# Splitting the product and sum steps of a kernel's first stage, reordering its loads, and storing its product in four pieces

### What does this kernel compute?

```python
# attention, per head
cum = cumsum(max(s, 0))
scores = q @ k.T / 8 + min(-(cum[i] - cum[j]), 0)     # causal
attn = softmax(scores) @ v
# first block (x: 2304 x 512)
h = ((x @ w1) * (x @ w2)) @ w3          # 512 -> 1024 -> 1024
x = h @ w_out                           # 1024 -> 512
# second block
h = x @ w_in                            # 512 -> 1024
y = layernorm(h * softmax(h)) * g_ln
out = y @ w_out2                        # 1024 -> 512
```

### What was edited?

For chunks 1 to 6 all eight high-by-high products now stand first, waiting for the high halves alone; the products with low halves follow and wait for the low halves. The running sums are in two pieces: `cum` after the low halves of chunk 2, the `rel` blocks after those of chunk 3. ScalarE's copy of the selectors moves to after chunk 3, its rounding of `rel` to after chunk 4, and the k residuals of pairs 0 and 1 on VectorE to after chunks 5 and 6. In SyncE's queue chunk 2 goes ahead of q and k of pair 0; k and q of pair 1 go between chunks 5 and 6; k and q of pair 2 and k of pair 3 are issued ahead of the loop over pairs. The product's store, one DMA of 2 MB from ScalarE's queue before, is four DMAs from SyncE's queue, interleaved with the first two loads of raw weights. No arithmetic is added or left out.

```diff
--- before.py
+++ after.py
@@ -58,7 +58,9 @@
 RT = PTOFF[NU] + P
 PTW = RT + P
 VALUES_AT = {2: (0, 1), 4: (2, 3), 6: (4, 5)}
-REL_AT, RELLO_AT = 2, 4
+SUMS_AT, REL_AT, RELLO_AT, SEL_AT = 2, 3, 4, 3
+KLO_AT = {5: 0, 6: 1}
+STORES = 4
 PREP = 5
 EARLY = 5
 CUM_STEPS = 4
@@ -262,7 +264,7 @@
                     src = w12[n]
                 elif n < NWA + NWO:
                     if n == NWA:
-                        e.wait_ge(w3o_stored, 16)
+                        e.wait_ge(w3o_stored, 16 * STORES)
                     m = n - NWA
                     src = w3o_dram[:, :, m * P:(m + 1) * P]
                 else:
@@ -288,36 +290,58 @@
             load_w0(0)
             e.dma_start(sp[:, :], s_in).then_inc(s_loaded, 16)
             load_w0(1)
+            load_w0(2)
             load_q(0)
             load_k(0, 0)
-            for c in range(2, FT):
+            for c in range(3, FT - 2):
+                load_w0(c)
+            load_k(1, 1)
+            e.wait_ge(prep_step, PREP)
+            load_q(1)
+            for c in range(FT - 2, FT):
                 load_w0(c)
             store_rel()
-            load_k(1, 1)
+            e.wait_ge(klo_ready, 1)
+            load_k(2, 0)
             e.wait_ge(rel_stored, 64)
             load_kb(0, 0)
-            load_v(0, 0)
-            load_v(1, 1)
+            load_kb(1, 1)
+            for p in range(2):
+                load_v(p, p)
+            e.wait_ge(prep_step, PREP * 2)
+            load_q(2)
+            e.wait_ge(klo_ready, 2)
+            load_k(3, 1)
             e.dma_start(g_sb[:, :, 0], g).then_inc(g_loaded, 16)
+
+            def store_w3o(n):
+
+                if n == 0:
+                    e.wait_ge(w3o_act, 4)
+                    e.wait_ge(w3o_dve, 4)
+                fs = slice(FT // STORES * n, FT // STORES * (n + 1))
+                e.dma_start(w3o_dram[:, fs, :], w3o_sb[:, fs, :]).then_inc(w3o_stored, 16)
+
+            store_w3o(0)
             for n in range(RAWS):
                 load_raw(n)
+                store_w3o(n + 1)
+            store_w3o(3)
+
             def load_pair(p, par, more=True):
 
-                if not isinstance(p, int) or p > 0:
-                    load_kb(p, par)
+                load_kb(p, par)
                 e.wait_ge(prep_step, PREP * (p + 1))
                 load_q(p + 1)
                 if more:
                     e.wait_ge(klo_ready, p + 1)
                     load_k(p + 2, par)
-                if not isinstance(p, int) or p >= 2:
-                    e.wait_ge(pv_all, p - 1)
-                    load_v(p, par)
-
-            for p in range(NWA):
+                e.wait_ge(pv_all, p - 1)
+                load_v(p, par)
+
+            for p in range(2, NWA):
                 load_pair(p, p % 2)
-                if p >= 2:
-                    load_raw(p)
+                load_raw(p)
             with e.Fori(NWA // 2, PAIRS // 2 - 1) as i:
                 for par in range(2):
                     load_pair(2 * i + par, par)
@@ -486,25 +510,34 @@
                         mm = e.matmul(ps[:, m, :], x[:, m * P:(m + 1) * P], y[:, F:F + DM], start=False, stop=False)
                 mm.then_inc(w0_used, 1)
 
-            def w0_chunk(c, par, stop):
+            def w0_product(m, par, x, y, stop):
+                return e.matmul(ps[:, m, :], x[:, par, m * P:(m + 1) * P], y[:, par, F:F + DM], start=False, stop=stop)
+
+            def w0_chunk(c, par):
+                e.wait_ge(w0_hi_ready, FIRST + c)
+                for m in range(FT):
+                    w0_product(m, par, w0_hi, w0_hi, False)
+                e.wait_ge(w0_lo_ready, FIRST + c)
+                for m in range(FT):
+                    w0_product(m, par, w0_hi, w0_lo, False)
+                    mm = w0_product(m, par, w0_lo, w0_hi, False)
+                mm.then_inc(w0_used, 1)
+
+            def w0_chunk_last(c, par):
                 e.wait_ge(w0_hi_ready, FIRST + c)
                 e.wait_ge(w0_lo_ready, FIRST + c)
                 for m in range(FT):
-                    for t, (x, y) in enumerate(((w0_hi, w0_hi), (w0_hi, w0_lo), (w0_lo, w0_hi))):
-                        mm = e.matmul(ps[:, m, :], x[:, par, m * P:(m + 1) * P], y[:, par, F:F + DM],
-                                      start=False, stop=stop and t == 2)
-                    if stop:
-                        mm.then_inc(w3o_mm, 1)
-                if not stop:
-                    mm.then_inc(w0_used, 1)
+                    w0_product(m, par, w0_hi, w0_hi, False)
+                    w0_product(m, par, w0_hi, w0_lo, False)
+                    w0_product(m, par, w0_lo, w0_hi, True).then_inc(w3o_mm, 1)
 
             w0_chunk0()
-            w0_chunk(1, 1, False)
+            w0_chunk(1, 1)
             with e.Fori(1, FT // 2 - 1) as i:
                 for par in range(2):
-                    w0_chunk(2 * i + par, par, False)
-            w0_chunk(FT - 2, 0, False)
-            w0_chunk(FT - 1, 1, True)
+                    w0_chunk(2 * i + par, par)
+            w0_chunk(FT - 2, 0)
+            w0_chunk_last(FT - 1, 1)
 
 
             def scores(p, i, par, u):
@@ -788,19 +821,17 @@
             w0_split(1, 0, 1)
             for c in range(2, FT):
                 w0_split(c, c // 2, c % 2)
-                if c == REL_AT:
+                if c == SEL_AT:
                     e.wait_ge(consts_ready, 1)
                     for par in range(2):
                         e.activation(qlo[par][64:KB, 0:1024 + P + TAIL], selq[64:KB, 0:1024 + P + TAIL], ACT.Copy)\
                             .then_inc(selq_copied, 1)
+                if c == RELLO_AT:
                     e.wait_ge(rel_ready, 1)
                     e.activation(rel_hi[:, :, :], rel[:, :, :], ACT.Copy).then_inc(relhi_ready, 1)
             for m in range(0, FT, 2):
                 e.wait_ge(w3o_mm, m + 1)
                 e.activation(w3o_sb[:, m, :], ps[:, m, :], ACT.Copy).then_inc(w3o_act, 1)
-            e.wait_ge(w3o_act, 4)
-            e.wait_ge(w3o_dve, 4)
-            e.dma_start(w3o_dram, w3o_sb[:, :, :]).then_inc(w3o_stored, 16)
 
             def exps(p, par, u):
                 e.wait_ge(nmax_ready[u], p + 1)
@@ -980,6 +1011,8 @@
                 for par in range(2):
                     link(e.memset(vv[par][TAIL:P, :, QT, :], 0.0))
                 link(e.tensor_tensor_scan(cum[:, :], sp[:, :], sp[:, :], 0.0, ALU.add, ALU.max))
+
+            def running_rows():
                 for t in range(NB):
                     last = min(P * (t + 1), S) - 1
                     ins = e.tensor_scalar(rel[:, t, :], cum[:, :], cum[:, last:last + 1], None, ALU.subtract)
@@ -1004,13 +1037,14 @@
                 e.wait_ge(w0_hi_ready, FIRST + c)
                 e.tensor_tensor(w0_lo[:, c % 2, :], w0_raw[:, c % 2, :], w0_hi[:, c % 2, :].bitcast(f32),
                                 ALU.subtract).then_inc(w0_lo_ready, 1)
-                if c == 1:
+                if c == SUMS_AT:
                     running_sums()
-                if c == 3:
-                    k_lo(0, 0)
+                if c == REL_AT:
+                    running_rows()
                 if c == RELLO_AT:
                     rel_split()
-            k_lo(1, 1)
+                if c in KLO_AT:
+                    k_lo(KLO_AT[c], KLO_AT[c])
             for m in range(1, FT, 2):
                 e.wait_ge(w3o_mm, m + 1)
                 e.tensor_copy(w3o_sb[:, m, :], ps[:, m, :]).then_inc(w3o_dve, 1)
```

### What does the profiler show before the change?

How to read it: one execution, slowest core, us unless ns; L and a number is a source line. 1 busy time by engine, 2 the same in 40 slices (tenths; PEclk the granted TensorE clock), 3 DMA queues, 4 the chain that set the end, 5 groups by cost and what they waited for, 6 DMA issues and landing times.

```text
span 777.6 us, 12915 instructions
## 1 busy us (share of the span) xinstructions
PE 755.7 (97%) x4902; PEld 671.3 (86%) x4902; DVE 388.7 (50%) x654; ACT 275.4 (35%) x607; POOL 173.7 (22%) x161
## 2 busy tenths in 40 slices
PE   8899899999999999999999999999899999999998
PEld 6687777777777999999999999999788888888886
DVE  5647677767776331221212302213886656656653
ACT  3426566565666322221222312213222232232222
POOL 5205868664350062000000000001730000000000
PEclk9999999999999999999999999999999999999999
DMA  7388787675642042000000000000100000000001
GB/s 226 122 238 240 191 200 204 167 180 127 153 126 71 1 141 77 1 1 0 0 0 0 0 0 0 0 1 1 54 1 28 13 27 27 13 27 27 13 27 40
DMA packets 25623, 53.79 MB, mean 69 GB/s; under 512 B 5120, under 2 KB 13312, under 8 KB 25472
## 3 DMA queue, kind: packets, MB, share of 16 engines
q1 hardware_dynamic: 25456, 51.37, 23.9%
q10 hardware_dynamic: 144, 2.10, 0.7%
HBM read 41.19 MB, written 7.55 MB: 63 GB/s over the span
## 4 chain that ended last, share of the span: by engine, by line
PE 74%; DVE 14%; ACT 6%; issue 4%; DMA 1%; SPq 0%; DVEq 0%; ACTq 0%
PE ps L636 26%; PE ps L751 13%; PE ps L726 12%; PE ps L697 12%; PE ps L494 4%; ACT prob L818 4%; DVE nmax L1028 4%; DVE kst L995 3%; DVE pT L1037 2%; PE ps L735 2%; PE ps L561 1%; DVE wb_lo L1114 1%; PE ps L593 1%; DMA w_raw<-w_out 1%; DVE rel L985 1%
## 5 line engine op out<-in xcount | busy, mean ns | idle before, releaser
L636 PE MATMUL ps<-x_hi,wa_hi 128*128 128x384 f32 x384 | 128.8, 335 | 0.0
L636 PE MATMUL ps<-x_hi,wa_lo 128*128 128x384 f32 x384 | 128.3, 334 | 0.0
L636 PE MATMUL ps<-x_lo,wa_hi 128*128 128x384 f32 x384 | 128.3, 334 | 0.0
L1062 DVE TENSOR_TENSOR ab<-a_sb,ps 128x384 f32<-128x384 f32 x48 | 26.6, 554 | 189.6 <-ACT a_sb L845 189.6
L818 ACT ACTIVATE prob<-ps,nmax 128x128 f32<-128x128 f32 (+2 forms) x144 | 79.6, 558 | 76.1 <-DVE nmax L1028 76.0
L636 PEld LDWEIGHTS ps<-x_hi,wa_hi 128*128 128x128 f32 x384 | 72.1, 188 | 0.2 <-issue 0.2
L636 PEld LDWEIGHTS ps<-x_lo,wa_hi 128*128 128x128 f32 x384 | 72.1, 188 | 0.0
L636 PEld LDWEIGHTS ps<-x_hi,wa_lo 128*128 128x128 f32 x384 | 72.1, 188 | 0.0
L845 ACT ACTIVATE a_sb<-ps 128x384 f32<-128x384 f32 x48 | 23.6, 492 | 129.3 <-PE ps L636 129.3
L1028 DVE TENSOR_REDUCE nmax<-ps 128x1 f32<-128x384 f32 (+4 forms) x112 | 66.9, 610 | 4.8 <-PE ps L534 1.4
L697 PE MATMUL ps<-ab_hi,wo_hi 128*128 128x384 f32 x192 | 64.3, 335 | 0.5 <-DVE ab_lo L1065 0.5
(11 more groups left out here) (133 smaller groups left out, 1496.0 us busy)
## 6 DMA issues: line engine op xcount, KB each, us to landing
qraw<-qT SPq DMA_DIRECT2D x32, 288.0 KB, 4.9
kraw<-kT SPq DMA_DIRECT2D x32, 288.0 KB, 4.5
kb<-kst SPq DMA_DIRECT2D x16, 288.0 KB
out<-osb SPq DMA_DIRECT2D x18, 256.0 KB, 2.0
vv<-v_main SPq DMA_DIRECT2D x16, 256.0 KB, 4.1
raw<-w SPq DMA_DIRECT2D x8, 512.0 KB, 6.6
w_raw<-w3T SPq DMA_DIRECT2D x7, 512.0 KB, 3.5
w_raw<-w_out SPq DMA_DIRECT2D x8, 256.0 KB, 4.7
```

What stands on the lines that cost most here:

```text
L636: mm = e.matmul(o, x[:, f, ws], y[:, k, :], start=(k == 0 and t == 0), stop=(k == KT - 1 and t == 2))
L1062: e.tensor_tensor(ab[:, f % 2, :], a_sb[:, f % 2, :], ps[:, 2 * (f % 2) + 1, 0:NT], ALU.mult)\
```

### How long did it take before?

| what | value |
|---|---|
| median of 3 runs (lowest to highest) | 777.85 us (776.14 to 778.98) |
| profiled execution, its time | 779.34 us |
| profiled execution, its span | 777.6 us |
| TensorE, busy share of the span | 97% |
| VectorE, ScalarE, GpSimd, busy share | 50%, 35%, 22% |
| first products of the stage end (chunk 0) | 11.8 us |
| last product of the first stage ends | 58.2 us |
| granted TensorE clock in 10 to 20 and 20 to 30 us | 0.83 in both |
| granted TensorE clock in 30 to 40 and 40 to 50 us | 1.00 in both |
| DMA share in 20 to 30 and 30 to 40 us | 0.35 and 0.31 |
| TensorE idle in 75 to 100 us | 3.5 us |

### Did it help?

The edit saved 1.2% of the run time.

The changed kernel takes 767.45 us (median of 4, 767.0 to 768.72) against 777.0 us before on the same chip (median of 4, 775.01 to 778.98). The ratio is 0.9883, 95% interval 0.9853 to 0.9913: 9.1 us faster (777.0 x 0.0117), between 6.8 and 11.4.

A forecast was written before the change was run, and what follows sets the result against it. The first stage should be bound by TensorE alone but VectorE interrupts it; gains of 6.5 us there and 4.0 us in the pairs, 10.5 us together, take 777.85 us to 767.3 us, range 762.5 to 772.5.

The forecast's parts named there:

- The stage's gain: First stage, chunks 1 to 7: ends about 7.1 us earlier without TensorE pauses, less 0.6 us, so 6.5 us.
- waits 4.5: First stage: TensorE waits for low halves twice, 4.5 us together, and the change removes these waits.
- a wait at chunk 4: First stage: a short wait may stay where low halves queue behind the rel blocks; 0.6 us taken off.
- still 5.99 us: Rel blocks keep their length; in the rival they stop TensorE at chunk 4, stores delay pairs, about 779 us; slower 0.02.
- The clock's term: First stage: granted clock 0.83 over 20 us after the gaps, against 1.00 later; without pauses about 2.6 us saved.
- the eight high products cover the low halves: First stage, each chunk: high products, about 1.9 us, run while the low halves are made, 1.68 us.
- VectorE's interruption: First stage: VectorE's five rel blocks, 5.99 us between low halves of chunks 1 and 2, make TensorE wait.
- The pair's gain: Pair 1 to pair 2: early load saves about 4.4 us of 16.7; queued stores may keep 0.4, so 4.0 us.
- pair 2's q arrive late by its load: Long pair interval: GpSimd starts pair 2's q at 72.32 us, after waiting 6.92 us for its load.
- the two terms: First stage's 6.5 us and the pairs' 4.0 us, claimed to add up to 10.5 us.
- everything behind depends on these stages in series: After first stage and pairs: all later work follows them, so the whole 10.5 us should reach the end.
- The sum, 10.5 us: Whole kernel: stage gain 6.5 us plus pair gain 4.0 us, taken from 777.85 us to give 767.3 us.

### Why was the prediction right, and where its reasons were not?

The forecast was 767.3 us; measured were 767.45 us. The main cause of the gain is that the first stage no longer interrupts TensorE, 8.2 us in the traces (58.2 to 49.9 us), together with pair 1's q and k copy being loaded before the stage ends. Without the second the first gained nothing: with the stage as changed and the queues behind it as before, the stage ended 7.1 us earlier and the kernel took 777.89 us, ratio 1.0005. That run also put the loads of pairs 2 and 3 and the store back; the wait it brought, 7.7 us, was for pair 1's k copy.

- **The stage's gain, forecast as 6.5 us (waits 4.5, clock 2.6, less 0.6 for a wait at chunk 4), was 8.2 us in the traces.** TensorE's two waits for low halves (4.5 us) went, and the clock, 0.83 in 10 to 30 us, is 1.00. The 0.6 us taken off for a wait at chunk 4 did not come: the five rel blocks were put down as "still 5.99 us" there, and took 2.42 us. The clock's term was too small: in the trace of before 16 products of the stage start about 0.43 us apart where the others start 0.23 us apart, which is 3.2 us (16 x 0.20). Two of the slow ones:

```profile
15.31 0.63 PE L494 MATMUL ps<-w_hi,w_lo 128*128 128x512 f32 x1
15.74 0.63 PE L494 MATMUL ps<-w_hi 128*128 128x512 f32 x1
```

- **What does it in the stage was named only in part.** The prediction had the eight high products cover the low halves. With that order undone in the changed kernel the stage ends 1.9 us later; with chunk 2's load put back behind q and k, 3.6 us later, which is still 4.6 us earlier than before. That load's line alone, in the kernel before, took 5.7 us off the stage and 3.3 us off the time (ratio 0.9957, 0.9930 to 0.9985). It was not in the sum at all. So the line alone, and the product order with the moved sums alone, each take off more than half of the 8.2 us, and they overlap (each figure is read from one trace); moving the sums by themselves was not tried. Moving the load ahead brings chunk 2 earlier and q and k later, so GpSimd works on them after the rel blocks and not over them: 2.23 us in place of 5.99, with the blocks where they had been.
- **One of the two waits was not VectorE's.** The prediction put both to VectorE's interruption. The first, 1.9 us, stands ahead of the rel blocks: it is for chunk 1, whose high halves ScalarE began only at 10.28 us, when their load had landed. With chunk 2's load ahead of q and k they began at 8.2 to 8.9 us in five traces, with it behind at 9.3 to 10.7 us in three.
- **That VectorE and GpSimd hold each other up was not seen.** The five blocks took 2.2 to 2.4 us in every kernel where GpSimd's work lay beside them for 0.4 us or not at all. Where it lay beside all of them they took 5.99 us (before) and 3.80 us (only the later loads and the store changed), and in the second case one of GpSimd's instructions was held up instead, 4.98 us in place of 2.4. The Trainium skill, page "SBUF — State Buffer", section "Who interferes with whom", says that VectorE in a two-port mode, which its tensor_scalar can enter, and GpSimd take one shared pair of ports, and that the later one waits for the whole instruction. The long cases agree with that rule: the instruction rsume, 0.17 us in most places, took 1.64 us where it began during a long GpSimd instruction, in the kernel before and with chunk 2's line alone, and ended within 0.1 us of it (81.08 and 81.05 us; 75.13 and 75.09 us). Not every overlap does: in the changed kernel it took 0.17 us at 69.81 us beside a GpSimd instruction from 69.66 to 69.96 us. A run that only delays GpSimd was not tried, so this cause is read from the overlaps.
- **The pair's gain, forecast as 4.0 us, was 4.4 us (16.66 to 12.22), for a reason next to the one given.** The prediction had pair 2's q arrive late by its load. It did, and TensorE waited 1.0 us for it; but the chain that ended last does not run through that wait. It runs through two VectorE instructions of pair 1 that were 3.2 us longer while GpSimd prepared pair 2 and, behind it, split raw weights, and then through TensorE's products at the lower clock (0.77 in 80 to 85 us). With chunk 2's line alone the first of the two was 1.1 us shorter, and so was the interval. With the stage as changed and the old queues, GpSimd had done both (until 75.39 us) before pair 1's two instructions began (77.56 us); they took 1.36 and 0.17 us, and the interval was 12.21 us although pair 2's q was still loaded from its old place.
- **That the two terms add was wrong.** Ratios to before: the stage with the old queues 1.0005 (0.9988 to 1.0022), the later loads and the store alone 0.9967 (0.9946 to 0.9988), both 0.9883 (0.9853 to 0.9913). Apart they give 0 and 2.6 us, together 9.1. With the stage alone changed, the 2 MB store of the product, which starts when the stage ends, was issued 1.0 us ahead of pair 1's k copy in place of 2.7 us behind it, the copy took 12.55 us to land, and TensorE waited 7.7 us for it, with the clock at 0.66 in 60 to 75 us. Where the copy is issued ahead of the store, that wait is absent: by 2.7 us with chunk 2's line alone (50.56 against 53.29 us), by 6.2 us with the store in one piece in the changed kernel (44.53 against 50.69 us). So the step "everything behind depends on these stages in series" left out a second path, the queue, that follows right behind the stage's end. The Trainium skill, page "DMA: Bandwidth & Descriptors", section "Issuing engines are not separate DMA queues", says that DMAs from several engines run on the same DMA engines and interleave. The case fits it: the store, issued by ScalarE, and the copy, issued by SyncE, were in flight together, and the DMA engines were busy for 0.99 of 50 to 60 us. What was not separated is how much of the 7.7 us is the store's: in that run pair 1's q was also ready late, at 61.6 us, which alone would have held TensorE about 3.6 us, and no run kept the old queue and only held the store back.
- **Why the time still fell into place.** The terms of the traces, 8.2 + 4.4 less 0.3 us lost before pair 1, make the 12.3 us of span; the time fell by 9.1. The profiled execution of before was 2.3 us above its median, and the kernel that differs from it only in the later loads and the store, and issues the same work up to chunk 5's load, had chunk 2's low halves 3.1 us earlier (18.62 against 21.75 us). So the waits read from that one trace were probably longer than usual; no second trace of before shows it. The sum, 10.5 us, was too small by the traces and too large by the times, started from the first median, 777.85 us, and met the measured time partly by that chance.
- **The store in four pieces brings nothing that can be measured:** in one piece 767.32 us against 767.45 us.

### What carries over to other kernels?

Before shortening a stage, look at what is issued when it ends: a large store that moves forward with it can pass a small load that does not, and the small load's reader then waits; issue what the next stage needs while the stage still runs. When an instruction takes two or three times as long in one place as elsewhere, read what the other engines do at that moment; moving a load can separate the two without touching either. Terms read from one profiled execution should be checked against the median: an execution above the median may have longer waits than most.

### What did the runs show of the hardware that was not expected?

- The five rel blocks, 32 x 576 float32 each, took 2.2 to 2.4 us where GpSimd ran beside them for 0.4 us or not at all, and 3.80 and 5.99 us where it ran beside all of them; in the case of 3.80 us GpSimd's own instruction of 64 x 1024 took 4.98 us in place of 2.4.
- A k copy of 45 KB, issued 1.0 us after a 2 MB store of another queue and behind 1 MB of raw weights, 0.6 MB of q and 0.9 MB of k in its own, took 12.55 us to land.
- The granted clock (1.00 is 2.4 GHz, half of it 1.2 GHz) stayed at 1.00 in 10 to 30 us with waits of 0.5 and 0.9 us in the stage (product order undone) and of 0.6 and 1.5 us (chunk 2 behind q and k), was 0.83 there in the kernel before with waits of 1.9 and 2.6 us, and 0.66 over 60 to 75 us around a wait of 7.7 us.
- The kernel before spreads over 773.6 to 780.8 us in 19 runs; the changed kernel over 767.0 to 768.7 in 4, and with the store in one piece over 766.7 to 767.7 in 4.
